# Linear attention feeding a mixture of experts: the bonus term written into the scores, turning and gate product merged, routing steps moved behind the masks, 16-bit counts

## What was changed

- The bonus enters before the product with v. DVE makes the per-row factors of the bonus one chunk ahead (`bonus`), ACT writes them as diagonal matrices into the score tiles (`diagonal`, eight 128x128 operations a chunk), and DVE copies the scores over them where the triangle is not zero (`copy_predicated`). The eight products of v (L612) are gone.
- y is turned back by a matmul with a constant `turner`, which holds the identity columns and beside them the gate weights of that pair of heads. So one product of 4 x 105 columns gives x and four parts of the logits; ACT copies the parts, and DVE sums them once for each phase. The transpose of x, its copy, and the gate product are gone (L1164, L633, L1195).
- The loop has one step less. In it PE makes y of chunk i-1 ahead of the scores of chunk i, and the scores have two pairs of PSUM banks.
- The routing steps of the first phase stand behind the masks in DVE's order, and `places(0)` and `counts(0)` behind or in the last step of the loop.
- POOL's order in a step is changed, k times r is made a step ahead with a ring of 4 tiles for it, the loads are ordered anew, and the second half of the first weights' loads moves two steps later.
- The table of counts that the engines load into registers is 16-bit instead of 32-bit.

```diff
     RING = 3
+    KRING = 4
     VRING = 4
+    TURN = 2 * Dh
+    TB = TURN + E + 1
     WT = 2
     MT = WT * P
...
         assert M_GROUP + NG <= M_ROWS
-        meta = sb("meta", [1, M_ENDS + E], I32)
+        meta = sb("meta", [1, M_ENDS + E], U16)
 
         gcol = sb("gcol", [P, KD])
...
-        xTa = attn("xTa", [P, D])
+        turner = attn("turner", [P, NP, TB])
+        parts = attn("parts", [P, NT, NP, E + 1])
         yTs = attn("yTs", [P, NP, P])
         le, _ = at("rows", 0, "le", [P, NT, E])
...
 
-        ROUTED = NT - 2
-        HALF_WEIGHTS = (2, 4, 6, 8)
+        ROUTED = PHASES[0][1] + 1
+        assert ROUTED + 3 == NT
+        HALF_WEIGHTS = (2, 4, 8, 10)
+        SCB = ((2, 3), (1, 7))
         CH1_LO, CH1_EARLY = (2, 4, 3, 5), 2
         assert CK == 2 * KD and len(CH1_LO) == CK - POOL_CK
...
                 sp.dma_start(wcol[hh * HALF:hh * HALF + Dh, :], w[hh]).then_inc(s_w_in, 16)
             load_t(0)
-            load_t(1)
-            load_v(0)
             load_kr(0)
             sp.dma_start(ub[:], u.broadcast_to([P, D])).then_inc(s_u_in, 16)
+            load_v(0)
+            load_t(1)
+            load_kr(1)
             for i in range(1, NT):
                 if i + 1 < NT:
+                    load_kr(i + 1)
                     load_t(i + 1)
...
+            def times_k(i):
+
+                need(pool, s_rku, i - B + 1)
+                pool.wait_ge(s_kr[i % KRING], 16 * (i // KRING + 1))
+                pool.tensor_tensor(rk[i % B][:], kr[i % KRING][:, 1].rearrange("p h d -> p (h d)"),
+                                   kr[i % KRING][:, 0].rearrange("p h d -> p (h d)"), ALU.mult).then_inc(s_rk, 1)
+
+            times_k(0)
             pool.wait_ge(s_tab, 1)
             scale_r(0)
-            for i in range(NT + 2):
-                if i < NT:
-                    b = i % B
-
-                    need(pool, s_rku, i - B + 1)
-                    pool.wait_ge(s_kr[i % RING], 16 * (i // RING + 1))
-                    pool.tensor_tensor(rk[b][:], kr[i % RING][:, 1].rearrange("p h d -> p (h d)"),
-                                       kr[i % RING][:, 0].rearrange("p h d -> p (h d)"), ALU.mult).then_inc(s_rk, 1)
+            for i in range(NT):
+                if i + 1 < NT:
+                    times_k(i + 1)
+                j = i - 2
+                if 0 <= j < NT - B:
+                    b = j % B
+
+                    pool.wait_ge(s_ss, j + 1)
+                    pool.wait_ge(s_yp, j + 1)
+                    pool.tensor_tensor(state[b][:], stsum[b][:], wst[:], ALU.mult).then_inc(s_st, 1)
                 if i + 1 < NT:
                     scale_r(i + 1)
                 if i < NT - B:
+                    b = i % B
 
                     if i == 0:
                         pool.wait_ge(s_tab, 2)
                     need(pool, s_u, i - B + 1)
-                    pool.tensor_tensor(ks[b][:].rearrange("p n (a d) -> p (n a) d", a=2)[:, :, 0:Dh], kr[i % RING][:, 0],
+                    pool.tensor_tensor(ks[b][:].rearrange("p n (a d) -> p (n a) d", a=2)[:, :, 0:Dh], kr[i % KRING][:, 0],
...
 
         @block.scalar
         def _(act):
-            def dg_times_v(j):
-                b = j % B
-                for h in range(H):
-                    last = act.activation(dv[b][:, h, :], vn[j % VRING][:, h, :], ACT.Copy, scale=dg[b][:, h:h + 1])
-                return last
+            def diagonal(i):
+
+                act.wait_ge(s_dg, i + 1)
+                need(act, s_yp, i - B + 1)
+                for h in range(2):
+                    for n in range(NP):
+                        x = 2 * n + h
+                        last = act.activation(sc[i % B][:, h, n, :], ident[:], ACT.Copy, scale=dg[i % B][:, x:x + 1])
+                    last.then_inc(s_dm, 1)
 
             def exps(ph):
                 act.wait_ge(s_sub, ph + 1)
                 act.activation(pe_[:, slice(*PHASES[ph])], le[:, slice(*PHASES[ph])], ACT.Exp).then_inc(s_exp, 1)
 
-            for i in range(NT + 2):
+            act.wait_ge(s_ident, 1)
+            for h in range(2):
+                act.copy(turner[:, :, h * Dh:(h + 1) * Dh],
+                         ident[:, h * HALF:h * HALF + Dh].unsqueeze(1).broadcast_to([P, NP, Dh]))
+            diagonal(0)
+            act.wait_ge(s_small, 16 * 2)
+            act.copy(turner[:, :, TURN:TB], wg[:]).then_inc(s_turn, 1)
+            for i in range(NT + 1):
                 if i in HALF_WEIGHTS:
 
                     act.wait_ge(s_v[i % VRING], 16 * (i // VRING + 1))
                     half = HALF_WEIGHTS.index(i)
                     load_weights(act, half // 2, (half % 2,))
+                j = i - 2
+                if 0 <= j < NT - 1:
+                    act.wait_ge(s_x, j + 1)
+                    act.copy(parts[:, j], bank[4][:, 0:NP * TB].rearrange("p (n c) -> p n c", n=NP)[:, :, TURN:TB]).then_inc(s_lg, 1)
+                if i > NT - CK:
+                    split_hi(act, 0, i - NT + CK - 1)
                 j = i - 1
-                if 0 <= j < NT:
-                    act.wait_ge(s_dg, j + 1)
-                    act.wait_ge(s_v[j % VRING], 16 * (j // VRING + 1))
-                    need(act, s_x, j - B + 1)
-                    dg_times_v(j).then_inc(s_dvp, 1)
-                if i >= 2:
-                    act.wait_ge(s_xt, i - 1)
-                    act.copy(xTa[:], bank[7][:, 0:D]).then_inc(s_xc, 1)
                 if 0 <= j < NT:
                     act.wait_ge(s_yp, j + 1)
                     need(act, s_bk, j)
                     act.copy(yTs[:].rearrange("p n t -> p (n t)"), bank[0][:]).then_inc(s_ye, 1)
-                if i == ROUTED:
+                if i + 1 < NT:
+                    diagonal(i + 1)
+                if i == ROUTED + 1:
                     act.wait_ge(s_row, 1)
                     n = PHASES[0][1] // B * P
                     act.activation(keep[:, 0:n], bank[6][0:B, 0:n], ACT.Relu, bias=goes_on[0][0:B, 0, 1:2], scale=-1.0).then_inc(s_keep, 1)
-                if i >= 2:
-                    act.wait_ge(s_lp, i - 1)
-                    act.copy(LG[:, i - 2, :], bank[7][:, D:D + E + 1]).then_inc(s_lg, 1)
-                if NT - CK - 1 <= i < NT - 1:
-                    split_hi(act, 0, i - NT + CK + 1)
-                if i == ROUTED:
                     exps(0)
             exps(1)
             tiles, before, _, behind, more = expert_regs(act)
...
                 n = q.stop - q.start
-                dve.wait_ge(s_lg, q.stop)
+                early = slice(q.start, min(q.stop, NT - 1))
+                dve.wait_ge(s_lg, early.stop)
+                sums = dve.tensor_reduce(LG[:, early], parts[:, early].rearrange("p t n e -> p t e n"), AX_X, ALU.add)
+                if q.stop == NT:
+
+                    dve.wait_ge(s_bk, NT)
+                    sums = dve.tensor_reduce(LG[:, NT - 1], bank[4][:, 0:NP * TB].rearrange("p (n c) -> p c n", n=NP)[:, TURN:TB],
+                                             AX_X, ALU.add)
+                link(sums)
                 link(dve.tensor_reduce(mx[:, q], LG[:, q, 0:E], AX_X, ALU.max))
                 bc_mx = mx[:, q].unsqueeze(2).broadcast_to([P, n, E])
                 link(dve.tensor_tensor(le[:, q], LG[:, q, 0:E], bc_mx, ALU.is_ge))
...
 
+            def bonus(i):
+
+                dve.wait_ge(s_rk, i + 1)
+                if i == 0:
+                    dve.wait_ge(s_u_in, 16)
+                need(dve, s_dg, i)
+                need(dve, s_dm, 2 * (i - B + 1))
+                dve.tensor_tensor(rku[:], rk[i % B][:], ub[:], ALU.mult).then_inc(s_rku, 1)
+                dve.wait_ge(s_rku, i + 1)
+                dve.tensor_reduce(dg[i % B][:], rku[:].rearrange("p (h d) -> p h d", h=H), AX_X, ALU.add).then_inc(s_dg, 1)
+
+            def take_x(j):
+
+                dve.wait_ge(s_bk, j + 1)
+                dve.tensor_copy(X[:, j, 0:D].rearrange("p (n c) -> p n c", n=NP),
+                                bank[4][:, 0:NP * TB].rearrange("p (n c) -> p n c", n=NP)[:, :, 0:TURN]).then_inc(s_x, 1)
+
+            bonus(0)
             scale_k(0)
             dve.wait_ge(s_wnt, 1)
             dve.tensor_copy(wnT, bank[5][:]).then_inc(s_tab, 1)
             dve.wait_ge(s_const, 1)
-            for i in range(NT + 2):
+            for i in range(NT + 1):
                 j = i - 2
-                if 0 <= j < NT:
-                    dve.wait_ge(s_bk, j + 1)
-                    dve.wait_ge(s_dvp, j + 1)
-                    dve.tensor_tensor(X[:, j, 0:D].rearrange("p (h d) -> p h d", h=H),
-                                      bank[4][:].rearrange("p (h d) -> p h d", h=H)[:, :, 0:Dh], dv[j % B][:], ALU.add).then_inc(s_x, 1)
-                if i == ROUTED:
-                    dve.wait_ge(s_late, 1)
-                    choose(0)
-                if i == ROUTED + 1:
-                    carry_on(0)
+                if j >= 0:
+                    take_x(j)
                 if 0 <= j < NT - B:
                     dve.wait_ge(s_u, j + 1)
```

(151 more changed lines are left out.)

1 line of the change is left out of this document (removed).

## The computation

```python
# attention with a decaying state: batch 2, 8 heads, 768 steps, head width 48
for t in range(S):
    cur = einsum('bhd,bhe->bhde', u[None] * kt, vt)           # the "bonus" of the step itself
    y[:, :, t] = einsum('bhd,bhde->bhe', rt, state + cur)
    state = w[None, :, :, None] * state + einsum('bhd,bhe->bhde', kt, vt)
# x = y with the heads side by side: (2, 768, 384)
# mixture of experts: 8 experts, 384 -> 1024 -> 384, one expert for each row
logits = x @ w_gate                                            # (.., 8)
local_gate = sigmoid(x @ w_local)                              # (.., 1)
e = argmax(logits[b, s]) if s == 0 or local_gate[b, s] < 0.5 else prev_e
p = softmax(logits[b, s])
out[b, s] = p[e] * (relu(x[b, s] @ w1[e]) @ w2[e])
# then an MLP on every row: x + relu(norm(x) * g @ w_ch1) @ w_ch2, 384 -> 1536 -> 384
```

## Where the time went without the edit

| | before |
|---|---|
| time, median of 3 runs | 405.65 us (405.03 to 409.16) |
| span of the profiled execution | 403.2 us |
| PE busy | 371.2 us, 92% |
| DVE busy | 218.5 us, 54% |
| ACT busy | 146.4 us, 36% |
| POOL busy | 135.4 us, 34% |

### Its profile

How to read it: one execution, slowest core, us unless ns; L and a number is a source line. 1 busy time by engine, 2 the same in 40 slices (tenths; PEclk the granted TensorE clock), 3 DMA queues, 4 the chain that set the end, 5 groups by cost and what they waited for, 6 DMA issues and landing times.

```text
span 403.2 us, 7428 instructions
## 1 busy us (share of the span) xinstructions
PE 371.2 (92%) x2792; PEld 344.3 (85%) x2792; DVE 218.5 (54%) x410; ACT 146.4 (36%) x296; POOL 135.4 (34%) x134
## 2 busy tenths in 40 slices
PE   7899999601999999999999999999999999999993
PEld 7788888501999999999999998889988899888993
DVE  6987668568275563737556696973224632233010
ACT  1556667400446373544637364521012310122000
POOL 5999872474506153260615210501100001000010
PEclk9999999955899999999999999999999999999998
DMA  6999950154958767495652702400000000100000
GB/s 195 401 399 387 381 221 2 62 198 146 383 170 343 262 250 286 163 369 180 260 199 78 274 3 51 149 2 20 29 31 0 2 20 21 39 1 2 20 36 24
DMA packets 17017, 61.06 MB, mean 151 GB/s; under 512 B 2128, under 2 KB 9808, under 8 KB 14672
## 3 DMA queue, kind: packets, MB, share of 16 engines
q10 hardware_dynamic: 2592, 29.89, 19.7%
q1 hardware_dynamic: 11952, 22.72, 16.3%
q0 software_dynamic: 2432, 7.92, 5.1%
HBM read 49.42 MB, written 11.10 MB: 150 GB/s over the span
## 4 chain that ended last, share of the span: by engine, by line
PE 86%; POOL 3%; DMA 2%; issue 2%; DVE 2%; SPq 2%; ACT 1%; DVEq 0%; ACTq 0%; POOLq 0%
PE bank L1233 24%; PE bank L1235 24%; PE bank L1234 23%; POOL xsort L523 3%; PE bank L1154 2%; PE bank L1182 2%; PE bank L1176 2%; PE bank L1195 2%; DMA vn<-in_rows_v 2%; PE bank L1213 1%; PE bank L1206 1%; PE bank L1245 1%; PE bank L1228 1%; PE bank L1164 1%; DVE split L373 1%
## 5 line engine op out<-in xcount | busy, mean ns | idle before, releaser
L368 ACT CAST split<-raw 128x1024 fp32r<-128x1024 f32 (+1 forms) x60 | 59.3, 1006 | 0.0
L1233 PE MATMUL bank<-xT,split 128*128 128x256 f32 x192 | 55.2, 287 | 3.8 <-DVE xT L936 3.8
L373 DVE TENSOR_TENSOR split<-raw,split 128x1024 fp32r<-128x1024 f32 (+1 forms) x40 | 53.1, 1349 | 3.6 <-DMA xsort<-X,cpos 1.8
L1235 PE MATMUL bank<-xT,split 128*128 128x256 f32 x192 | 55.0, 286 | 0.0
L1234 PE MATMUL bank<-xT,split 128*128 128x256 f32 x192 | 55.0, 286 | 0.0
L602 POOL DMA_INDIRECT out<-orow,cpos x12 | 11.7, 974 | 127.1 <-DVE orow L1065 127.1
L373 POOL TENSOR_TENSOR split<-raw,split 128x1024 fp32r<-128x1024 f32 (+1 forms) x20 | 46.8, 2363 | 11.4 <-ACT split L368 11.3
L1233 PE MATMUL bank<-split,h2T 128*128 128x384 f32 x144 | 48.6, 338 | 0.0
L1235 PE MATMUL bank<-split,h2T 128*128 128x384 f32 x144 | 48.2, 335 | 0.0
L1234 PE MATMUL bank<-split,h2T 128*128 128x384 f32 x144 | 48.2, 334 | 0.0
L729 ACT ACTIVATE h2T<-bank 128x512 fp32r<-128x512 f32 x36 | 21.5, 598 | 72.8 <-PE bank L1235 70.7
(11 more groups left out here) (163 smaller groups left out, 683.4 us busy)
## 6 DMA issues: line engine op xcount, KB each, us to landing
raw<-in_wexp ACTq DMA_DIRECT2D x16, 1536.0 KB, 9.1
tin<-in_rkT SPq DMA_DIRECT2D x12, 512.0 KB, 6.9
kr<-in_rows_kr SPq DMA_DIRECT2D x12, 384.0 KB, 7.5
raw<-in_wch ACTq DMA_DIRECT2D x2, 2304.0 KB, 9.5
xsort<-zeros SPq DMA_DIRECT2D x8, 388.0 KB
X<-xsort SPq DMA_DIRECT2D x8, 388.0 KB, 6.1
ysort<-yrow POOLq DMA_DIRECT2D x8, 388.0 KB, 7.2
X<-ysort SPq DMA_DIRECT2D x3, 776.0 KB, 6.1
```

The costliest lines, as they stand in the source:

```text
L368: act.copy(hi, src).then_inc(s_hi, 1)
L373: eng.tensor_tensor(lo, src, hi.bitcast(F32), ALU.subtract).then_inc(s_lop if c < POOL_CK else s_lod, 1)
L1233: pe.matmul(dst, stationary[0], moving[0], start=first, stop=False)
L1235: return pe.matmul(dst, stationary[1], moving[0], start=False, stop=last)
```

## A guess before measuring

The prediction took PE alone to bound the attention loop, then four near-equal engines: 0.8 us saved a chunk, 8 us over about ten, less about 0.7 us for the counts, end 7.5 us earlier. It predicted 398 us, 394 to 402.5.

## Timing with the edit

The kernel now needs 2.0% more time.

| | before | after |
|---|---|---|
| time, median | 406.36 us (405.03 to 409.16, 4 runs) | 414.71 us (414.06 to 414.99, 4 runs) |
| ratio after / before | | 1.0195, 95% interval 1.0164 to 1.0225, so clear of 1 |
| span of the profiled execution | 403.2 us | 413.3 us |
| PE busy | 371.2 us | 369.3 us |
| DVE busy | 218.5 us | 221.8 us |

The account below looks back on a forecast made before the run.

Parts of the forecast that it names:

- The experts' stage moves with them: Experts' stage: it only shifts with the scatters' start, first scatter near 68 us; end 7.5 us earlier.
- the 16-bit table I count as nothing: Table of counts loaded into registers: making it 16-bit was priced at no time.
- The counts ... give back about 0.7 us: Ahead of the first scatter: counts now wait for the last y product, losing about 0.7 us.
- 4.7 us a chunk: Attention loop: a chunk falls from 5.54 to 4.7 us, 0.8 us saved, over about ten chunks 8 us.
- PE needs 4.3 us: Attention loop: without second transpose (0.47 us) and gate product (0.77 us), PE is left at about 4.3 us a chunk.
- handovers between four near-equal engines: Attention loop: PE 4.3, POOL 4.2, DVE 4.0, ACT near 4.2 us; with handovers, 4.7 us a chunk.
- the limit that I had put at 4.2 us: POOL in the attention loop: four operations a chunk at a mean of 1.05 us, so 4.2 us.
- The first chunks ... gain little: Start of the attention loop: the first chunks wait for loads, so they gain little; no size given.
- The predicated copy: DVE's masks: if it costs what the mask multiplication does, 0.68 us a half, DVE's work stays level.
- strongest way to a slower end: DVE: predicated copy takes twice 0.68 us, chunk 6 us, time about 410 us; chance of any slower end 0.07.

## Looking back

### Why the prediction was wrong

The prediction was 398 us, 7.5 us faster; measured were 414.71 us, 8.35 us slower (ratio 1.0195). The main cause is the order of two transfers outside the attention: the load of the rows of the experts' second tile (388 KB) was issued 0.7 us behind 3 MB of weights, where it had been 0.6 us ahead of them. With that order alone put back the time was 409.0 us, 5.7 us less. The second cause is one small operation behind a large one on ScalarE (ACT): with it alone repaired 410.33 us, 4.4 us less. Both repaired (the weights held until the rows have landed) gave 404.68 us, a ratio of 0.9953 (0.9928 to 0.9977), so the change without them is a gain, but 2 us and not 7.5.

- **"The experts' stage moves with them" (with the scatters) failed, and "the 16-bit table I count as nothing" with it.** The stage's start did move with the scatters, 25.2 us behind the first where it was 25.3. But from its first product to the end it took 309.2 us instead of 302.6. The second tile's rows, issued behind the weights, took 13.1 us; while both queues had work they moved equal numbers of packets, 130 and 127 in 4 us, of 10.8 and 1.6 KB. PE waited 3.9 us for the rows and then ran at 0.58 of its clock from 120 to 125 us. Making ACT issue the weights behind the rows, without waiting for them to land, brought the use of the rows by GpSimd (POOL) from 13.5 to 4.7 us behind their issue, that stretch to 303.2 us, and 5.7 us of time. What turned the order is, for 1.1 of 1.3 us, the table: SyncE's register load took 0.97 us with 32-bit counts and 2.08 us with 16-bit ones. In the kernel before, 16-bit counts alone turned the order too. That the table alone turns it in the kernel after is worked out from the issue times; a 32-bit table in that kernel was not run. In the kernel before, the same turn cost only 1.0 us (407.32 us), since its rows took 10.0 us. Why 3 us less is open: up to 12.3 us behind the weights' issue both traces move much the same, but then one has nothing left, and the other moves 24 last packets in 2 us.
- **"The counts ... give back about 0.7 us" was mis-sized, and beside it a term was missing.** The counts and places, which now wait for the last y, put the first scatter 3.3 us behind the last product with v even in the kernel with both repairs, where it was 1.7 us: 1.6 us and not 0.7. The missing term is larger. The last chunk's product with v came 9.1 us behind the one before it, not 4.7. ACT makes the keep mask of the routing (which rows keep the expert of the row before) behind the last chunk's diagonal matrices (2.45 us); VectorE (DVE), which works in program order, waited 1.9 us for it and with it the copy of x and the last masks; PE paused 1.8 us for the routing's scan and 0.9 us more one group later, its clock fell to half, and three groups took 5.7 us instead of 3.1. With the mask ahead of the diagonal the first scatter moved from 78.84 to 74.63 us. With the waits left in and 32 matmuls of zeros in the first pause, it moved to 76.10 us and the time by 3.5 us: more than half of this loss is the clock.
- **"4.7 us a chunk" came out (4.78 us measured), but by luck.** I held that PE needs 4.3 us and that handovers between four near-equal engines add 0.4. PE itself takes 4.78 and was busy without a gap for five chunks: the turning product is eight passes, 1.07 us, where four transposes took 0.59 us, and I had priced it like them, 0.48 us too low. With plain transposes in its place the chunk took 4.48 us, and there POOL, 4.5 us without a pause, was the limit that I had put at 4.2 us; its product rT had grown from 1.28 to 1.59 us while DVE was busier (90% of the time instead of 74%).
- **"The first chunks ... gain little" failed.** They lost: the first product with v started at 16.89 us, not 13.38, because DVE makes each bonus a chunk ahead of the masks, and the first masks wait for the second chunk's load. From chunk 0 to chunk 10 the loop gained 6.8 us (48.8 instead of 55.5 us); 3.5 of it were lost at the start. The cheap repair of the start did not pay: with both repairs and a new order of the first steps the first product came at 14.28 us, that of chunk 3 at 31.67 us, and the time stayed (405.16 beside 404.68 us).
- **The predicated copy was no danger.** It took 0.72 us a half where the mask took 0.68 us. My strongest way to a slower end was not the one that came.

The sum, in medians: 406.4 before, 5.9 for the rows (weights held until they land), 4.4 for the keep mask, and about -2 for all the rest, which is 414.7. The -2 is what is left over, not measured by itself. In the traces the rest is the loop's 6.8 us less the start's 3.5, less about 1 us in the last chunks and the 1.6 us for counts and places: with both repairs the first scatter starts at 74.58 us, 0.7 us ahead of before, and the span is 0.5 us shorter. The rest of the 2 us is not in this pair of traces: the kernel before spreads over 5 us, and its profiled execution was one of the faster ones.

### What to carry to other kernels

Before pricing a change, look at where two queues' issues stand within a microsecond of each other at the start of the next stage: here a small load of short rows issued behind megabytes in long packets waited for nearly all of them, and a change of a microsecond anywhere ahead of it can turn the order. Put the small load first by a semaphore and not by luck. When steps are moved behind others on an in-order engine, walk the first and the last round of the loop: an average chunk gains as computed, but the time is lost in the round where a short operation that another engine needs stands behind a long one. A pause on PE can cost more than the pause, as the fill of zero matmuls shows; but such a fill has to last until the work comes, over every wait on the way. And price an operation by its passes when its kind changes: a plain product is not a transpose.

### What the hardware showed that I had not expected

- With the counts in 16 bits SyncE's stretch from one row load over its register loads to the next took 3.17 to 3.21 us in all thirteen traces that have them, with 32 bits 2.08 us.
- An f32 product with the identity beside other columns takes eight passes and 1.07 us for four blocks; four transposes of the same blocks 0.58 us.
- Two hardware queues in contention moved 130 and 127 packets in 4 us, whatever their sizes: 1.40 and 0.20 MB.
- PE's granted clock fell to half behind pauses of 1.8 and 0.9 us with one group between them in the last chunk, and did not behind one pause of 0.9 or 1.05 us there. It also fell in a pause of 5.04 us at the start, where the group behind it took 1.95 us instead of 1.08.
- The kernel before spreads from 404.7 to 410.0 us over its runs. One cause can be seen in one trace of a variant of it (16-bit counts, weights held), where chunk 2 started 3 to 4 us later than in the others, among the first loads; what decides it was not tried.
